# Turning the attention's weighted sums back by transposing DMAs instead of TensorE

## The edit

ScalarE's copy of the weighted sums now writes two planes of 16-bit halves (all low halves, then all high halves of the 32-bit words). SyncE turns the planes with a transposing DMA; GpSimd interleaves the halves again, adds the two parts and multiplies by the inverse sum. There are three sets of planes, one for each pair of a head. The three transfers of a head are issued between the moves of the head after next; two of the three finished sums stand between GpSimd's rank product and its subtraction in the choice of clusters. The waits that guarded PSUM by the added parts now look at ScalarE's copy.

```diff
+        planes = [gate[:, i * PAIR:(i + 1) * PAIR].bitcast(U16).rearrange("p (h n) -> p h n", h=2)
+                  for i in range(NT // 2)]
+        turned_planes = [conv_all[:, i * PAIR:(i + 1) * PAIR].bitcast(U16).rearrange("p (h t n) -> p h t n", h=2, t=2)
+                         for i in range(NT // 2)]
+        joined_planes = joined_flat[:].bitcast(U16).rearrange("p (t n h) -> p t n h", t=2, h=2)
+        joined_parts = joined_flat[:].rearrange("p (t n) -> p t n", t=2)
...
+            def turn_planes(h, m):
+                r = NT // 2 * h + m
+                sp.wait_ge(weighted_out, r + 1)
...
+                    sp.wait_ge(planes_joined, r - 2)
...
+                sp.dma_start(turned_planes[m].rearrange("p h t n -> p (h t) n"),
+                             planes[m].rearrange("p h n -> p (h n)"), transpose=True).then_inc(planes_turned[m], 16)
...
-                for dst, src in (*high_parts(par), *low_rows(par)):
+                for i, (dst, src) in enumerate((*high_parts(par), *low_rows(par))):
                     sp.dma_start(dst.bitcast(F32), src.bitcast(F32)).then_inc(parts_moved[par], 16)
+                    if i in (1, 3) and not first:
+                        turn_planes(h - 2, i // 2)
 
                 sp.wait_ge(clusters_out, h + 1)
                 sp.dma_start(cluster_dram[par], cluster_T[:].bitcast(F32)).then_inc(clusters_stored, 16)
+                if not first:
+                    turn_planes(h - 2, 2)
                 sp.wait_ge(clusters_stored, 16 * h)
...
             load_pair(1)
+            for h in (NH - 2, NH - 1):
+                for m in range(NT // 2):
+                    turn_planes(h, m)
...
-            def normalize(g, par, b, m):
+            def finish(g, par, b, m):
...
-                pool.wait_ge(parts_added, r + 1)
+                pool.wait_ge(planes_turned[m], 16 * h + 16)
                 pool.wait_ge(sums_guarded, 2 * h + 2)
                 pool.sem_inc(passed_pool, 1)
-                pool.tensor_tensor(x[:, b, 2 * m:2 * m + 2, bass.ds((h - b * H) * D, D)],
-                                   both_parts[(NT // 2 * par + m) % 2][:],
+                pool.tensor_copy(joined_planes, turned_planes[m].rearrange("p h t n -> p t n h")
+                                 ).then_inc(planes_joined, 1)
+                pool.wait_ge(planes_joined, r + 1)
+                pool.tensor_tensor(both_parts[:], joined_parts[:, :, 0:D], joined_parts[:, :, D:P], ALU.add
+                                   ).then_inc(parts_added, 1)
+                pool.wait_ge(parts_added, r + 1)
+                pool.tensor_tensor(x[:, b, 2 * m:2 * m + 2, bass.ds((h - b * H) * D, D)], both_parts[:],
                                    inv_sum[par][:, 2 * m:2 * m + 2].unsqueeze(2).broadcast_to([P, 2, D]),
                                    ALU.mult).then_inc(pair_done, 1)
...
-            def pair_of_heads(g, b, last=False):
-                choose(2 * g)
-                normalize(g - 1, 0, b, 0)
+            def pair_of_heads(g, b, b_ahead, last=False):
+
+                choose(2 * g, between=None if b_ahead is None else lambda: finish_rest(g - 2, 1, b_ahead))
                 low_qk(g, 1)
                 if not last:
                     scale_qk(g + 1, 0)
-                normalize(g - 1, 0, b, 1)
                 split_v(g, 0)
-                normalize(g - 1, 0, b, 2)
-                choose(2 * g + 1)
-                normalize(g - 1, 1, b, 0)
+                finish(g - 1, 0, b, 0)
+                choose(2 * g + 1, between=lambda: finish_rest(g - 1, 0, b))
...
             def take_weighted(h, par, m):
...
-                    act.wait_ge(turned_back, r)
-                nc.scalar.copy(weighted_T[:], bank(pair_bank(par, m), PAIR)).then_inc(weighted_out, 1)
+                    act.wait_ge(planes_turned[m], 16 * h)
+                nc.scalar.copy(planes[m], bank(pair_bank(par, m), PAIR).bitcast(U16).rearrange("p (n h) -> p h n", h=2)
+                               ).then_inc(weighted_out, 1)
...
-            def add_parts(h, par, m):
-                nc.vector.tensor_reduce(both_parts[(NT // 2 * par + m) % 2][:], parts, AX.X, ALU.add
...
-            def turn_back(h, par, m):
-
-                pe.wait_ge(weighted_out, NT // 2 * h + m + 1)
-                for t in range(2):
-                    last = nc.tensor.transpose(bank(pair_bank(par, m))[:, PAIR + t * P:PAIR + (t + 1) * P],
-                                               weighted_T[:, t * P:(t + 1) * P], identity[:])
```

More of the change, by code:

```diff
@@ L29 @@
 BF16 = mybir.dt.bfloat16
+U16 = mybir.dt.uint16
 ALU = mybir.AluOpType
@@ L120, in build @@
         v_parts = [sb(f"v_parts{i}", [P, NT, 2, D], F32R) for i in range(2)]
-        weighted_T = sb("weighted_T", [P, PAIR])
+        joined_flat = sb("joined_parts", [P, PAIR])
         row_sum = [sb(f"row_sum{i}", [P, NT]) for i in range(2)]
@@ L124, in build @@
         inv_sum = [sb(f"inv_sum{i}", [P, NT]) for i in range(2)]
-        both_parts = [sb(f"both_parts{i}", [P, 2, D]) for i in range(2)]
+        both_parts = sb("both_parts", [P, 2, D])
         x = sb("x", [P, B, NT, DM])
@@ L248, in build @@
         weighted_out = sem("weighted_out")
-        turned_back = sem("turned_back")
+        planes_turned = [sem(f"planes_turned_{i}") for i in range(NT // 2)]
+        planes_joined = sem("planes_joined")
         parts_added = sem("parts_added")
@@ L431, in load_v @@
                 sp.dma_start(v_raw[par][:], v_heads[h]).then_inc(v_loaded[par], 16)
+            def turn_planes(h, m):
+                r = NT // 2 * h + m
+                sp.wait_ge(weighted_out, r + 1)
+                sp.sem_inc(passed_sp, 1)
+                if not (isinstance(h, int) and h == 0):
+                    sp.wait_ge(planes_joined, r - 2)
+                sp.sem_inc(passed_sp, 1)
+                sp.dma_start(turned_planes[m].rearrange("p h t n -> p (h t) n"),
+                             planes[m].rearrange("p h n -> p (h n)"), transpose=True).then_inc(planes_turned[m], 16)
             def head(g, par, first=False, last=False):
@@ L477, in _ @@
                 sp.dma_start(V_raw[i * R:(i + 1) * R, :], V).then_inc(mix_loaded, 16)
-            with sp.Fori(1, NH // 2 - 1) as g:
+            head(1, 0)
+            head(1, 1)
+            with sp.Fori(2, NH // 2 - 1) as g:
                 head(g, 0)
@@ L578, in low_qk, with choose @@
                                    ALU.subtract).then_inc(qk_split, 1)
-            def choose(h):
+            def choose(h, between=None):
                 pool.wait_ge(best_marked, h + 1)
@@ L584, in choose @@
                                    descending[:].unsqueeze(1).broadcast_to([P, QK, C]), ALU.mult).then_inc(ranked, 1)
+                if between:
+                    between()
                 pool.wait_ge(rank_chosen, h + 1)
@@ L618, in split_v, with finish_rest @@
                                    ALU.subtract).then_inc(v_split, 1)
-            def pair_of_heads(g, b, last=False):
-                choose(2 * g)
-                normalize(g - 1, 0, b, 0)
+            def finish_rest(g, par, b):
+                finish(g, par, b, 1)
+                finish(g, par, b, 2)
+            def pair_of_heads(g, b, b_ahead, last=False):
+                choose(2 * g, between=None if b_ahead is None else lambda: finish_rest(g - 2, 1, b_ahead))
                 low_qk(g, 1)
@@ L633, in pair_of_heads @@
                     scale_qk(g + 1, 1)
-                normalize(g - 1, 1, b, 1)
                 split_v(g, 1)
-                normalize(g - 1, 1, b, 2)
+                finish(g - 1, 1, b, 0)
             pool.wait_ge(scale_set, 2)
@@ L651, in _ @@
             scale_qk(1, 1)
[L652 to L655, removed]
+            pair_of_heads(1, 0, None)
+            with pool.Fori(2, H // 2 + 1) as g:
+                pair_of_heads(g, 0, 0)
+            pair_of_heads(H // 2 + 1, 1, 0)
+            with pool.Fori(H // 2 + 2, NH // 2 - 1) as g:
+                pair_of_heads(g, 1, 1)
+            pair_of_heads(NH // 2 - 1, 1, 1, last=True)
             def low_A(q, k):
@@ L723, in prepare @@
                         low_A(q, k)
+            last_pair = NH // 2 - 1
+            finish_rest(last_pair - 1, 1, B - 1)
             sum_first()
-            for m in range(NT // 2):
-                normalize(NH // 2 - 1, 0, B - 1, m)
+            finish(last_pair, 0, B - 1, 0)
             for i in range(len(FIRST_BLOCKS)):
                 first_high_A(i)
+            finish(last_pair, 0, B - 1, 1)
+            finish(last_pair, 0, B - 1, 2)
             for i in range(len(FIRST_BLOCKS)):
@@ L734, in _ @@
             for m in range(NT // 2):
-                normalize(NH // 2 - 1, 1, B - 1, m)
+                finish(last_pair, 1, B - 1, m)
             low_B(1)
@@ L797, in take_weighted @@
             def take_weighted(h, par, m):
-                r = NT // 2 * h + m
-                act.wait_ge(weighted, r + 1)
-                if not (isinstance(r, int) and r == 0):
```

(31 more changed lines are left out.)

## The program it belongs to

```python
q_assign = np.argmax(np.einsum('bhsd,hcd->bhsc', q_n, c_n), axis=-1)
k_assign = np.argmax(np.einsum('bhsd,hcd->bhsc', k_n, c_n), axis=-1)
mask = q_assign[:, :, :, None] == k_assign[:, :, None, :]
scores = np.where(mask, scale * np.matmul(q, k.transpose(0, 1, 3, 2)), -1000000000.0)
attn = np.exp(scores - np.max(scores, axis=-1, keepdims=True))
attn = attn / (np.sum(attn, axis=-1, keepdims=True) + 1e-09)
x = np.matmul(attn, v)
...
u = x + ((x.T @ U) @ V).T;  y = u + relu(u @ w_ch1) @ w_ch2        # first MLP
h = relu(y @ w_in);  out = (h * sigmoid(conv3(h))) @ w_out          # second MLP
```

## Where the time went without the edit

| | |
|---|---|
| time, median of 3 (lowest, highest) | 660.63 us (660.18, 660.68) |
| profiled execution, its span | 661.09 us, 659.3 us |
| busy PE / DVE / ACT / POOL, whole span | 99% / 71% / 63% / 44% |
| busy DVE, ACT in the attention stage (tenths by slice) | 8 to 9, 7 to 8 |
| granted TensorE clock | 1.0 throughout |
| move of split q or k, 192 KB, issue to landing | 2.8 to 4.1 us |
| cluster rows, 48 KB, issue to landing | 1.8 and 1.9 us |

### Its profile

How to read it: one execution, slowest core, us unless ns; L and a number is a source line. 1 busy time by engine, 2 the same in 40 slices (tenths; PEclk the granted TensorE clock), 3 DMA queues, 4 the chain that set the end, 5 groups by cost and what they waited for, 6 DMA issues and landing times. The chain is left out here.

```text
span 659.3 us, 12963 instructions
## 1 busy us (share of the span) xinstructions
PE 649.8 (99%) x4228; PEld 608.8 (92%) x4228; DVE 468.4 (71%) x819; ACT 417.3 (63%) x883; POOL 286.9 (44%) x340
## 2 busy tenths in 40 slices
PE   8999999999999999999999999999999999999997
PEld 8799999999999999999999899999999999999996
DVE  6899999999999987864444765544443478867565
ACT  6788888888888787754444454455443447556554
POOL 4556666555566343265555455677754100000000
PEclk9999999999999999999999999999999999999999
DMA  6565544555553331012222122222221212222422
GB/s 161 155 157 134 137 124 122 127 147 148 145 138 102 90 97 49 17 49 65 71 78 81 62 71 72 63 66 64 65 65 33 68 46 64 65 65 64 129 81 95
DMA packets 36238, 59.85 MB, mean 91 GB/s; under 512 B 7968, under 2 KB 14336, under 8 KB 36192
## 3 DMA queue, kind: packets, MB, share of 16 engines
q1 hardware_dynamic: 35968, 59.03, 31.9%
q10 hardware_dynamic: 224, 0.23, 0.1%
HBM read 36.72 MB, written 4.62 MB: 63 GB/s over the span
## 5 line engine op out<-in xcount | busy, mean ns | idle before, releaser
L1184 DVE TENSOR_TENSOR probs_T_lo<-psum,probs_T_hi 128x384 fp32r<-128x384 f32 x192 | 97.6, 550 | 4.4 <-ACT probs_T_hi L792 4.4
L1173 DVE TENSOR_REDUCE neg_max<-psum 128x1 f32<-128x768 f32 x96 | 91.4, 953 | 9.6 <-PE psum L1572 6.4
L782 ACT ACTIVATE probs<-psum,neg_max 128x768 f32<-128x768 f32 x96 | 87.6, 913 | 4.0 <-DVE neg_max L1173 3.3
L1584 PE MATMUL psum<-identity,probs 128*128 128x128 f32 x576 | 79.4, 273 | 1.3 <-DVE probs_T_lo L1184 1.3
L1606 PE MATMUL psum<-probs_T_hi,v_parts 128*128 128x256 f32 x288 | 79.2, 305 | 0.0
L704 POOL TENSOR_TENSOR k_B<-rawB,q_B 128x512 fp32r<-128x512 f32 x32 | 42.4, 1325 | 70.5 <-ACT q_B L862 70.5
L1606 PE MATMUL psum<-probs_T_lo,v_parts 128*128 128x256 f32 x288 | 72.3, 281 | 0.0
L1572 PE MATMUL psum<-k_A,q_A 128*128 128x512 f32 x192 | 69.9, 366 | 2.2 <-DMA q_A<-qk_lo 1.3
L1584 PEld LDWEIGHTS psum<-identity,probs 128*128 128x128 f32 x576 | 65.3, 140 | 2.7 <-issue 2.1
L1572 PE MATMUL psum<-k_B,q_B 80*128 80x512 f32 x192 | 60.7, 340 | 0.0
L792 ACT CAST probs_T_hi<-psum 128x384 fp32r<-128x384 f32 x96 | 46.1, 480 | 22.2 <-PE psum L1584 21.3
(11 more groups left out here) (231 smaller groups left out, 1867.4 us busy)
## 6 DMA issues: line engine op xcount, KB each, us to landing
rawB<-in_moe_w_ch SPq DMA_DIRECT2D x32, 256.0 KB, 2.6
k_A<-qk_hi SPq DMA_DIRECT2D x30, 192.0 KB, 4.1
rawA<-in_moe_w_ch SPq DMA_DIRECT2D x16, 256.0 KB, 3.1
qk_raw<-in_moe_w_ch SPq DMA_DIRECT2D x16, 256.0 KB, 3.1
rawA<-in_moe_w_in SPq DMA_DIRECT2D x16, 256.0 KB, 3.0
rawB<-in_moe_w_out SPq DMA_DIRECT2D x16, 256.0 KB, 2.6
qk_raw<-in_q SPq DMA_DIRECT2D x16, 192.0 KB, 3.2
v_raw<-in_v SPq DMA_DIRECT2D x16, 192.0 KB, 2.4
```

What stands on the lines that cost most here:

```text
L782: nc.scalar.activation(probs[s][:], psum[:, s * 2 * BANK:s * 2 * BANK + S], ACT.Exp, bias=neg_max[:, i % 4:i % 4 + 1], scale=1.0, accum_ou ...
L1173: nc.vector.tensor_reduce(neg_max[:, i % 4:i % 4 + 1], psum[:, s:s + S], AX.X, ALU.max, negate=True).then_inc(maxed, 1)
L1184: nc.vector.tensor_tensor(lo[:, t0:t1, cols], bank(b, (t1 - t0) * P).rearrange("p (t n) -> p t n", n=P), hi[:, t0:t1, cols].bitcast(F32), ...
L1584: last = nc.tensor.transpose(psum[:, at:at + P], probs[i % 2][:, t * P:(t + 1) * P], identity[:])
```

## Forecast, written ahead of the run

The prediction took TensorE, without measurable idle time in the attention stage, as the bound, with ScalarE taking over as tightest. It summed 660.6 - 7 (kept of 10.6) + 1.5 (given back) to about 655 us, range 645 to 672 us.

## Measured

Slower: a run takes 1.7% more time than it did.

The changed kernel takes 672.83 us (671.55 to 675.88, 4 runs) beside 660.65 us before: a ratio of 1.0172, 95% interval 1.0148 to 1.0195. It is 12 us slower, just outside the range given.

The account below looks back on a forecast made before the run.

Parts of the forecast that it names:

- TensorE's 48 pairs of transposes: Attention stage: each pair costs TensorE about 0.22 us, so removing 48 is worth 10.6 us at most, some 7 kept.
- ScalarE's longer copy: Attention stage: twice as many 16-bit elements add roughly 0.2 us to a 0.374 us copy, 10 us over the kernel.
- GpSimd's wait in the choice of clusters: Between rank product and subtraction, 3.60 us: two finished sums go in and may just overfill it, delaying the clusters.
- The end of the stage: End of the attention stage: gains a transfer's landing on the last head's sums, perhaps 1 us.
- some 0.5 us of slack: SyncE's queue: the third transposing transfer goes right ahead of the cluster rows' loads, which have that slack a head.
- the less likely side: Transfers hold SyncE's queue or DMA rings 1.5 us and more, ScalarE's gain is lost: about 668 us; slower had 0.38.

## Afterwards

### Why the prediction was wrong

**The outcome and its cause.** 655 us was forecast, 645 to 672; measured 672.83, ratio 1.0172. The main cause is the time that issuing a transposing transfer takes in SyncE's queue: 1.20 us each, three a head. It delays the transfers behind it, above all the loads of the cluster rows (rows of each head's score operands that are stored to DRAM and loaded back), and TensorE waits for these. With the 48 transfers left out the kernel took 655.85 us; with them left out and the queue merely held at the same places, for some 0.2 us longer than an issue takes, 676.58 us, and TensorE waited for the cluster rows as often and as long as in the changed kernel (12 times, 8.3 us; 12 times, 8.6 us); with plain transfers of the same bytes, which issue in 0.48 us, 659.40 us. Times follow the time in the queue, not the bytes.

**What was right.** That taking TensorE's 48 pairs of transposes off the path is worth something, at most 10.6 us by the forecast, of which some 7 were to remain: without the transfers 5.8 us remain (ratio 0.9913). That ScalarE's longer copy is about 0.2 us (0.587 instead of 0.374); that this copy is what takes the rest of the 10.6 us is not shown. That two finished sums just about fill GpSimd's wait in the choice of clusters was right too: in one head the second ended at 204.64 us and the rank that GpSimd waits for came at 204.68, and in the thirteen heads with such sums they never ended more than 0.06 us after the rank. So this gave back next to nothing. The end of the stage, priced at perhaps 1 us, gave back nothing either: from the last load of cluster rows to the end both kernels take 429.5 to 429.9 us.

**The step that failed.** The forecast gave back 1.5 us of the 7 gained, for the fuller wait of GpSimd, the third transfer and the end of the stage together; the transfers alone cost 17 us (672.83 less 655.85). It saw the place: the third transfer stands ahead of the cluster rows' loads, with some 0.5 us of slack, and 0.7 was measured. But it took the 1.5 us without working out how long the issue holds the loads, and left an issue of 1.5 us with loads 1 us late to the less likely side, at 668 us. That side is what happened, and at a higher price. In one head of the changed kernel SyncE must first wait for ScalarE's copy, which ends 1.34 us after the store's issue (207.88 to 209.22), and only then does the issue of 1.20 us begin, so that the first load goes out 2.85 us after the store instead of 1.68, 1.17 us late, and the second, which TensorE's score needs, 1.36 us late. The score then waits 0.65 us. The profile puts 8.6 us in 12 heads down to these loads; two more waits, 1.54 and 1.89 us, end just as long after a load (2.05 and 2.17 us, beside 2.08) and are read as the same, so that it is 12.0 us in all fourteen heads. The forecast had also no price for the issue: the trace before has plain transfers of 0.3 to 0.6 us and no transposing one, and the range should have been wider for that.

The Trainium skill bears on this: "DMA: Bandwidth & Descriptors", section "Why a DMA increments its semaphore by 16 and not by 1", gives in the table at its end, for what it calls the previous generations, one push command for each tile of a transposing transfer from SBUF to SBUF, and counts it as time of the sequencer, apart from the transfer of data. The trace agrees in kind, 1.20 us of issue beside 0.48 for a plain transfer of the same 128 KB; the number of commands isn't seen in it.

**What the forecast didn't see at all.** The first two transfers do harm as well, by what the trace shows. They stand between the moves of split q and k, and each holds the moves behind it; with the third out of the way the last two moves ended up right ahead of the cluster rows' store (0.04 us in one head, and the loads went 3.5 us after the store). With the third transfer alone put behind the loads the kernel took 666.19 us, 10 us above the run without transfers, and the store's median landing was 2.5 us instead of 1.7. How much of the 10 us belongs to the first two, and how much to the third in its new place, was not separated. With all three put behind the loads it took 681.34 us: they then hold the queue for 4.2 us at a stretch, and GpSimd waits 30 us in all for sums that come late; from the last load of cluster rows to the end its profiled execution took 437.8 us instead of 429.5, with a wait of TensorE of 5.96 us for the last sums. That none of the three orders tried gets below the kernel before is shown; that no order can is not.

**The clock adds to it.** Behind some of the waits TensorE's granted clock falls. Stretches of the changed kernel (us, busy us of PE, PEld, DVE, ACT, POOL with counts, granted clock, DMA share, GB/s):

```profile
40.00:42.00 2.00, 2.00 (x20) 1.94 (x18) 1.95 (x4) 1.77 (x5) 1.91 (x4) 1.00 0.34 70
42.00:45.00 3.00, 1.46 (x6) 1.26 (x6) 0.97 (x3) 1.07 (x3) 1.19 (x3) 0.81 0.67 170
45.00:48.00 3.00, 3.00 (x18) 3.00 (x18) 1.69 (x3) 1.56 (x4) 1.58 (x3) 0.63 0.69 190
48.00:51.00 3.00, 3.00 (x24) 2.83 (x23) 2.62 (x7) 2.63 (x7) 1.94 (x5) 1.00 0.83 145
```

TensorE had waited 1.54 us ahead of 43.59 us; then part of the time runs at the lower level, 1.2 instead of 2.4 GHz. That head took 16.51 us and the other one with a fallen clock 16.65, where quiet heads took 15.05: the lower clock and the longer wait ahead of it together are some 3 of the 12 us. The length of the wait alone doesn't tell when the clock falls: one of 0.67 us ahead of 90.53 us was followed by 0.77 and 0.66 over 6 us, one of 1.15 us ahead of 168.30 left the clock at 1.0. The profiled execution without the transfers has no wait on the cluster rows, and there the clock was 1.0 throughout; so the fall is read as a consequence of the waits.

**What stays open.** The plain transfers still cost some 3.6 us (659.40 less 655.85). Whether that is their 0.48 us of issue or their bytes on the rings was not separated, nor what the transposing form's small packets cost beside its issue. The held queue shows that the time in the queue is enough for the whole loss, but its hold was somewhat longer than an issue, so a small part may be the packets'. Why 5.8 us of the 10.6 remain without transfers is not shown either: halving ScalarE's copy changed the time by 0.8 us only (666.19 to 665.39), but in a kernel that still had the transfers and their waits.

### What to carry to other kernels

When work moves from an engine to a DMA, price three things: the transfer, its landing, and the time that its issue takes in the queue of the engine that issues it; the last delays every transfer behind it. In an in-order queue, list what stands behind the new entry and how much slack that has, and count from when the entry can start, not from when the queue is free. An engine at 99% busy says that a saving there is worth having, but a wait of half a microsecond in each round takes it back.

### What was not expected of the hardware

- A transposing transfer of 128 KB (128 x 512 elements of 16 bits) takes 1.20 us to issue, a plain one of the same bytes 0.48; its landing, 2.4 us at the median, is near the plain one's (2.0 over the whole run; from 60 to 210 us it is 2.4 beside 2.6). Three in a row took 4.2 us to issue.
- It goes out in 544 packets under 512 bytes on average: the whole kernel's packets of that size rose from 7,968 to 34,080 with 48 transfers. An estimate from the queue's shares (37.6% of 670.9 us less 31.9% of 659.3 us, by 48) is 0.9 us of all 16 DMA engines each.
